# Expert tiles turned by SBUF transfers and VectorE squares instead of TensorE transposes

**Trace summary.** The page is one execution under the profiler, slowest core; times in us unless marked ns, Lnnn a source line. Parts: engine busy times, 40 slices in busy tenths (PEclk is TensorE's granted clock), DMA queues, the critical chain, the costliest instruction groups (busy, mean ns, idle before and its releaser), DMA issues.

```text
span 1009.3 us, 17631 instructions
## 1 busy us (share of the span) xinstructions
PE 984.3 (98%) x5968; PEld 852.7 (84%) x5969; DVE 495.3 (49%) x1003; ACT 435.1 (43%) x756; POOL 136.5 (14%) x171
## 2 busy tenths in 40 slices
PE   6999999999999999999999999999999999999995
PEld 5888888888888888898888988888888888888884
DVE  3653455455455456456366597554223424345553
ACT  2764444444543544534544546333223323335442
POOL 3012101001001001001000002021111211211210
PEclk9999999999999999999999999999999999999998
DMA  8523211112112012012021014146111212452830
GB/s 330 188 104 127 73 32 54 52 35 73 39 40 79 28 47 84 23 52 83 4 71 44 32 43 146 53 175 243 43 42 47 111 42 68 182 200 65 339 125 21
DMA packets 28774, 91.83 MB, mean 91 GB/s; under 512 B 4062, under 2 KB 4190, under 8 KB 23584
## 3 DMA queue, kind: packets, MB, share of 16 engines
q1 hardware_dynamic: 23904, 76.48, 21.4%
q0 software_dynamic: 4800, 14.42, 4.4%
HBM read 78.30 MB, written 13.89 MB: 91 GB/s over the span
## 4 chain that ended last, share of the span: by engine, by line
PE 90%; DVE 4%; ACT 2%; issue 2%; DMA 1%; DVEq 0%; POOL 0%; SPq 0%; ACTq 0%; POOLq 0%
PE ps L1357 25%; PE ps L1340 25%; PE ps L1446 16%; PE ps L1471 13%; PE ps L1253 3%; PE ps L1456 3%; PE ps L1261 2%; PE ps L1430 1%; PE ps L1278 1%; ACT W L692 1%; PE ps L1270 1%; DVE arena L859 1%; DMA arena<-x_rows,arena 1%; DMA arena<-table 1%; DVE W L1074 0%
## 5 line engine op out<-in xcount | busy, mean ns | idle before, releaser
L1357 PE MATMUL ps<-W,GS 128*128 128x512 f32 x1152 | 280.0, 396 | 1.8 <-DVE GS L848 1.8
L1340 PE MATMUL ps<-XS,W 128*128 128x384 f32 x1536 | 278.9, 336 | 2.1 <-DVE XS L811 1.6
L1340 PEld LDWEIGHTS ps<-XS,W 128*128 128x128 f32 x1536 | 269.4, 188 | 8.0 <-DVE XS L811 1.8
L1357 PEld LDWEIGHTS ps<-W,GS 128*128 128x128 f32 x1152 | 212.3, 188 | 51.0 <-issue 3.1
L1446 PE MATMUL ps<-W,XS 128*128 (+1 forms) x696 | 172.4, 397 | 2.4 <-DVE XS L1078 2.4
L844 DVE SCALAR_TENSOR_TENSOR arena<-ps,arena 128x384 f32<-128x384 f32 x128 | 71.1, 556 | 204.3 <-ACT arena L642 204.2
L1471 PE MATMUL ps<-W,XS 128*128 (+1 forms) x696 | 165.7, 393 | 1.2 <-DVE XS L1084 1.2
L638 ACT ACTIVATE arena<-ps 128x384 f32<-128x384 f32 x128 | 62.8, 490 | 221.7 <-PE ps L1340 189.0
L1446 PEld LDWEIGHTS ps<-W,XS 128*128 128x128 f32 x696 | 129.3, 190 | 29.7 <-issue 4.5
L1471 PEld LDWEIGHTS ps<-W,XS 128*128 128x128 f32 x696 | 128.5, 188 | 27.0 <-issue 1.4
L859 DVE CUSTOM_DVE_ANT_0 arena<-arena 128x512 bf16<-128x512 f32 x168 | 118.3, 743 | 0.0
(11 more groups left out here) (167 smaller groups left out, 591.9 us busy)
## 6 DMA issues: line engine op xcount, KB each, us to landing
arena<-w SPq DMA_DIRECT2D x32, 1024.0 KB, 6.3
arena<-kT SPq DMA_DIRECT2D x24, 256.0 KB, 2.9
arena<-qT SPq DMA_DIRECT2D x24, 256.0 KB, 3.3
arena<-v SPq DMA_DIRECT2D x24, 256.0 KB, 4.3
arena<-k SPq DMA_DIRECT2D x24, 256.0 KB, 4.4
x_rows<-arena SPq DMA_DIRECT2D x24, 256.0 KB, 4.9
arena<-w_out SPq DMA_DIRECT2D x4, 1024.0 KB, 5.0
arena<-w_in SPq DMA_DIRECT2D x3, 1024.0 KB, 5.0
```

What stands on the lines that cost most here:

```text
L1340: last = pe.matmul(ps_h[g % 2], w_in_s[a][:, g // 4, k_, (g % 4) * P:(g % 4 + 1) * P], xs[half][b][:, k_, :], start=(k_ == 0 and a + b == ...
L1357: last = pe.matmul(ps_x[s], GS[:, g % 2, a, s * P:(s + 1) * P], w_out_s[b][:, g, :], start=(g == 0 and a + b == 0), stop=(g == GF - 1 and ...
```

**Timings so far.**

| | us |
|---|---|
| median of 3 runs | 1009.94 (1009.11 to 1012.53) |
| the profiled execution | 1011.04 |
| span of its trace | 1009.3 |
| PE (TensorE matmul) busy | 984.3 (98%) |
| PEld (TensorE weight load) busy | 852.7 (84%) |
| DVE (VectorE) busy | 495.3 (49%) |
| ACT (ScalarE) busy | 435.1 (43%) |
| POOL (GpSimd) busy | 136.5 (14%) |
| DMA | 91.83 MB, mean 91 GB/s |

**Reference program.**

```python
# attn: y[t] = scale * q[t] @ state, state = gamma * state + outer(k[t], v[t]);  B, H, S, D = 4, 8, 768, 64
x = np.ascontiguousarray(attn_out.transpose(0, 2, 1, 3)).reshape(B * S, H * D)     # 3072 x 512
h = x @ moe_w_in                                                                   # 512 -> 2048
g = np.maximum(h, 0.0) + np.log1p(np.exp(-np.abs(h)))
x = g @ moe_w_out                                                                  # 2048 -> 512
logits = x @ w_gate                                                                # 8 experts
expert_idx = np.argmax(logits, axis=1)
probs = np.exp(logits - logits.max(-1, keepdims=True))
probs /= probs.sum(-1, keepdims=True) + 1e-09
gate_w = probs[np.arange(N), expert_idx]
for e in range(E):
    mask = expert_idx == e
    h = np.maximum(x[mask] @ w1[e], 0.0)                                           # 512 -> 1024
    out[mask] = gate_w[mask, None] * (h @ w2[e])                                   # 1024 -> 512
```

**Patch.** h is no longer transposed on TensorE. After the relu, ScalarE issues four DMAs from SBUF to SBUF; each moves one quarter of the 1024 columns of all 128 rows to one group of 32 partitions (`h_by_quarter`), 512 KB in all. VectorE then transposes that layout in 32 x 32 squares into PSUM (`h_transposed`), where ScalarE and VectorE take the high and the low part as before. From the fifth tile on, x is gathered by four indirect DMAs of 512-byte quarter rows (`gather`), and VectorE transposes the squares into PSUM (`tile_x_transposed`). The four early tiles keep a single gather and the TensorE transpose of x. The indices of the quarters are spread with four more matmuls and a few VectorE operations (`spread_lanes`, `spread_slots`, `late_slots`). The rows of w1 and w2 are reordered on input to match the new order of the contraction index. On VectorE, the operations on h of tile j+1 now come before the scaling of tile j.

```diff
@@ -126,6 +128,7 @@
 
         tx = [XS[:, 0, a, 0:KD * P] for a in range(2)]
         th = [XS[:, 1, a, 0:FE] for a in range(2)]
+        h_q = GS[:].bitcast(F32).rearrange("p b a t -> p (b a t)")[:, 0:FE]
 
 
         ARENA = 47 * 256
@@ -325,6 +339,22 @@
         def x_of(a, cols):
 
             return a[:, :, cols].rearrange("p (b k) t -> p b k t", b=2)
+
+        def by_quarter(a):
+
+            return a.rearrange("p (t k l) -> p k t l", t=QT, k=KD)
+
+        def x_pieces(a, t):
+
+            return blk(a, KD) if isinstance(t, int) and t < TA else by_quarter(a)
+
+        def tx_pieces(a, t):
+
+            return blk(a, KD) if isinstance(t, int) and t < TA else a.rearrange("p (k t l) -> p k t l", k=KD, t=QT)
+
+        def landed(t, i):
+
+            return 16 * (t // 2 + 1) if isinstance(t, int) and t < TA else 16 * (TA // 2) + 16 * QT * i
 
         def chunk_of(c6):
 
@@ -505,14 +535,26 @@
 
             bound = pool.to_reg(NTOK - 1)
             early_bound = pool.to_reg(EC * P - 1)
-
-            def gather(t, q):
-                pool.tensor_copy(src_c[q], src_i[:, bass.ds(t, 1)]).then_inc(s_ic, 1)
+            quarter_bound = pool.to_reg(NTOK * QT - 1)
+            x_quarters = x_rows.rearrange("n (q f) -> (n q) f", q=QT)
+
+            def gather_early(t, q):
+                pool.tensor_copy(src_c[q], src_i[:, t:t + 1]).then_inc(s_ic, 1)
                 pool.wait_ge(s_ic, t + 1)
                 pool.sem_inc(s_turn, 1)
-                pool.indirect_dma_start(out=x_in[q], out_offset=None, in_=x_rows[0:EC * P, :] if isinstance(t, int) and t < TA else x_rows,
+                pool.indirect_dma_start(out=x_in[q], out_offset=None, in_=x_rows[0:EC * P, :],
                                         in_offset=bass.IndirectOffsetOnAxis(ap=src_c[q].bitcast(U32), axis=0),
-                                        bounds_check=early_bound if isinstance(t, int) and t < TA else bound, oob_is_err=False).then_inc(s_gx[q], 16)
+                                        bounds_check=early_bound, oob_is_err=False).then_inc(s_gx[q], 16)
+
+            def gather(t, q):
+
+                pool.tensor_copy(src_cq[:, q, :], src_q[:, bass.ds(t - TA, 1), :].rearrange("p o b -> p (o b)")).then_inc(s_ic, 1)
+                pool.wait_ge(s_ic, t + 1)
+                pool.sem_inc(s_turn, 1)
+                for b in range(QT):
+                    pool.indirect_dma_start(out=x_in[q][:, b * P:(b + 1) * P], out_offset=None, in_=x_quarters,
+                                            in_offset=bass.IndirectOffsetOnAxis(ap=src_cq[:, q, b:b + 1].bitcast(U32), axis=0),
+                                            bounds_check=quarter_bound, oob_is_err=False).then_inc(s_gx[q], 16)
 
             def scatter(t, q):
                 pool.wait_ge(s_y, t + 1)
@@ -537,12 +579,14 @@
 
             pool.wait_ge(s_src, 1)
             stored(EC // SUB)
-            gather(0, 0)
-            gather(1, 1)
+            gather_early(0, 0)
+            gather_early(1, 1)
             pool.wait_ge(s_idx, 1)
             pool.wait_ge(s_tx, 1)
-            gather(2, 0)
-            tile(0, 0)
+            gather_early(2, 0)
+            pool.wait_ge(s_tx, 2)
+            gather_early(3, 1)
+            scatter(0, 0)
             pool.wait_ge(s_tx, 3)
             pool.wait_ge(s_src, 2)
             stored(NBLK)
@@ -695,13 +739,22 @@
                 act.wait_ge(s_tx, t + 1)
                 if not (isinstance(t, int) and t == 0):
                     act.wait_ge(s_m1, 2 * t)
-                act.activation(tx[0], ps_tx, ACT.Copy).then_inc(s_uhi, 1)
+                act.activation(tx_pieces(tx[0], t), x_pieces(ps_tx, t), ACT.Copy).then_inc(s_uhi, 1)
 
             def relu(t, n):
                 act.wait_ge(s_m1, 2 * t + n + 1)
                 if not (isinstance(t, int) and t == 0):
+                    act.wait_ge(s_hq, 16 * QT * t)
+                act.activation(h_sb[:, n * 512:(n + 1) * 512], ps_h1[n], ACT.Relu).then_inc(s_relu, 1)
+
+            def h_by_quarter(t):
+
+                act.wait_ge(s_relu, 2 * t + 2)
+                if not (isinstance(t, int) and t == 0):
                     act.wait_ge(s_th, 2 * t)
-                act.activation(h_sb[:, n * 512:(n + 1) * 512], ps_h1[n], ACT.Relu).then_inc(s_relu, 1)
+                for b in range(QT):
+                    act.dma_start(h_q[b * QL:(b + 1) * QL, :].rearrange("i (a f) -> i a f", a=QT),
+                                  h_sb[:, b * FE // QT:(b + 1) * FE // QT]).then_inc(s_hq, 16)
 
             def h_high(t):
                 for n in range(2):
@@ -719,10 +772,12 @@
                 act.activation(xT_last[s], ps_xT[s], ACT.Copy).then_inc(s_lc, 1)
             relu(0, 1)
             tile_x_high(1)
+            h_by_quarter(0)
             exp_of(late_wide[0], 2)
             h_high(0)
             relu(1, 0)
             relu(1, 1)
+            h_by_quarter(1)
             tile_x_high(2)
             act.wait_ge(s_sel, 1)
             act.activation(slots.rearrange("p (c w t) -> p c w t", w=2, t=TT)[:, :, 0, :],
@@ -752,6 +807,7 @@
                 if ahead >= 1:
                     relu(j + 1, 0)
                     relu(j + 1, 1)
+                    h_by_quarter(j + 1)
                 if ahead >= 2:
                     tile_x_high(j + 2)
                 if refills and ahead >= 1:
@@ -1075,7 +1131,37 @@
 
             def tile_x_low(t):
                 dve.wait_ge(s_uhi, t + 1)
-                dve.tensor_tensor(tx[1], ps_tx, tx[0].bitcast(F32), ALU.subtract).then_inc(s_ulo, 1)
+                dve.tensor_tensor(tx_pieces(tx[1], t), x_pieces(ps_tx, t), tx_pieces(tx[0].bitcast(F32), t),
+                                  ALU.subtract).then_inc(s_ulo, 1)
+
+            def tile_x_transposed(t, q, i):
+
+                dve.wait_ge(s_ulo, t)
+                dve.wait_ge(s_gx[q], landed(t, i))
+                dve.transpose(ps_tx.rearrange("p (t k l) -> p t k l", t=QT, k=KD),
+                              x_in[q].rearrange("p (t l k) -> p t k l", t=QT, k=KD)).then_inc(s_tx, 1)
+
+            def spread_lanes():
+
+                done(dve.tensor_copy(lane32_i, iota))
+                done(dve.tensor_scalar(lane32_i, lane32_i, QL - 1, None, ALU.bitwise_and))
+                done(dve.tensor_copy(lane32_f, lane32_i))
+                for b in range(QT):
+                    dve.tensor_scalar(spread[:, b * P:(b + 1) * P], lane32_f, float(b * QL), tok, ALU.add, ALU.is_equal
+                                      ).then_inc(s_rep, 1)
+                done(dve.tensor_copy(quarter_i, tok))
+                done(dve.tensor_scalar(quarter_i, quarter_i, QL.bit_length() - 1, None, ALU.arith_shift_right))
+                done(dve.tensor_copy(quarter_f, quarter_i))
+                done(dve.tensor_scalar(quarter_f, quarter_f, -float(QT * P), None, ALU.add))
+
+            def h_transposed(t):
+
+                dve.wait_ge(s_hq, 16 * QT * t + 16 * QT)
+                for n in range(2):
+                    if not (isinstance(t, int) and t == 0):
+                        dve.wait_ge(s_tlo, 2 * t + n - 1)
+                    squares = h_q.rearrange("p (a k l) -> p a k l", a=QT, l=QL)[:, :, 4 * n:4 * n + 4, :]
+                    dve.transpose(ps_th[n].rearrange("p (k i a) -> p a k i", a=QT, i=QL), squares).then_inc(s_th, 1)
 
             def h_low(t):
                 for n in range(2):
@@ -1118,13 +1204,22 @@
                 sl = slots.rearrange("p (c w t) -> p c w t", w=2, t=TT)
                 dve.tensor_tensor(sl[:, :, 1, :], by(sel, TT), inner(chunk1, TT), ALU.mult).then_inc(s_sl, 1)
 
+            def late_slots():
+
+                dve.wait_ge(s_pi, 1)
+                dve.tensor_copy(inv_b, ps_inv).then_inc(s_invb, 1)
+
             def late_indices():
 
                 inv = by(ps_inv, TT)
-                dve.wait_ge(s_pi, 1)
+                rows = ps_spread.rearrange("p (b w t) -> p b w t", b=QT, w=2)
+                row3 = by(row_f, TT)
+                dve.wait_ge(s_rows, 1)
+                done(dve.tensor_scalar(row3, rows[:, :, 1, :], float(QT * P), quarter_f, ALU.mult, ALU.add))
+                done(dve.scalar_tensor_tensor(row3, rows[:, :, 0, :], float(QT), row3, ALU.mult, ALU.add))
+                dve.tensor_scalar(src_q[:].rearrange("p t b -> p b t"), row3, 0.0, None, ALU.max).then_inc(s_src, 1)
                 done(dve.tensor_scalar(f32s[0], inv[:, 1, :], float(P), -float(P), ALU.mult, ALU.add))
                 done(dve.tensor_tensor(f32s[0], f32s[0], inv[:, 0, :], ALU.add))
-                dve.tensor_scalar(src_i[:, TA:TJ], f32s[0], 0.0, None, ALU.max).then_inc(s_src, 1)
                 done(dve.tensor_scalar(f32s[1], inv[:, 1, :], 0.0, 2.0 * NTOK, ALU.is_equal, ALU.mult))
                 dve.tensor_tensor(dst_i[:, TA:TJ], f32s[1], f32s[0], ALU.add).then_inc(s_idx, 1)
 
@@ -1165,21 +1260,27 @@
 
             tile_x_low(0)
             tile_x_low(1)
+            spread_lanes()
             dve.wait_ge(s_lg, 1)
```

(110 more changed lines are left out.)

**Estimate beforehand.** The prediction took TensorE to set the pace in the expert stage. From 1010 us it took 36 us of transposes and added 9 for changes of expert, 3 for the first tile and 2 for the last: 988 us, range 974 to 1020.

**Effect.** The edit cost 4.1% of the run time.

The changed kernel takes 1052.85 us (median of 4 runs, 1050.73 to 1054.47) against 1011.24 us of the kernel before: a ratio of 1.041 with a 95% interval of 1.038 to 1.044. It is 4.1% slower. The prediction was 988 us.

The account below looks back on a forecast made before the run.

Parts of the forecast that it names:

- for six or seven changes of expert: Expert stage: h's longer way not always fitting beside weight loads or behind a VectorE split, 1 to 2 us each, 9 us.
- The two mechanisms that it named: At changes of expert: h's way beside 1 MB weight loads of 6.3 us, or behind a weight split on VectorE.
- does not always fit: h's way, 8 to 9 us, was said not always to fit beside weight loads or behind a VectorE split.
- The room in a quiet tile: From first-layer end until TensorE needs h: 8 to 9 us of work in 10.9 us, 2 us to spare.
- The transposes taken away: TensorE's h transposes of 29 tiles (0.87 us each) and x transposes of 25 (0.44 us each), saving 36.2 us.
- the 5 us: Longer way of h at the ends: 3 us lost in the first tile, about 2 us more in the last.
- The other side that was named: Slower transfer or transposes of h: every tile waits 1.5 us, every expert change 4 us; 61 us, 1040 us; slower 0.18.

**Why the prediction was wrong.**

**The main cause.** Turning h by transfer and squares makes its way to the second layer 9.7 us long, and 10.3 us with VectorE's scaling behind it, in a period of 10.9 us. At a change of expert the weight splits stand ahead of the squares in one tile, and the loads that they set free run beside the transfer in the next; the period has no room for either, and TensorE stops. With weight loads and splits cut to a sixteenth (most weights are then left out) the changed kernel takes 980.3 us; with both as they are, 1052.9 us. So the work at changes of expert costs it 72.6 us. It costs the kernel before 4.3 us (1011.2 against 1006.9 us with the same cuts). The 26.6 us that the change gains without that work do not pay for it: 41.6 us slower in all.

**The step that failed.** The prediction added, over the kernel before, "for six or seven changes of expert" 1 to 2 us each, 9 us. The two mechanisms that it named were there, a load beside the transfer and a split ahead of the squares, but the term measured 72.6 - 4.3 = 68.3 us, over seven times as much. Four things were left out or sized too low:

- The transfer beside a load of weights: 10.4 to 11.9 us after the last issue, against 3.4 to 4.3 us with light loads. The prediction had 4 us and "does not always fit". With only the loads lightened the kernel took 1025.1 us, 28 us less.
- The splits: ScalarE's takes 3.7 us and VectorE's, which follows it half by half, 4.5 us, and the squares come behind both. In one such tile the chain from the second relu to the second layer was 15.1 us long and the stall 4.25 us, though the squares did not wait for their data at all. With only the splits shortened the kernel took 1035.2 us, 18 us less.
- The room in a quiet tile. The prediction had 8 to 9 us of 10.9, with 2 us to spare; the trace has 10.3 us and 0.4 us to spare. ScalarE issues the four transfers one after the other, 2.6 us in all, so the transfer took 6.4 us from the first issue to the squares where 4 us were put down, and the scaling of y, 0.7 us, was not counted. This alone stops nothing, and a kernel with a way 1.4 us shorter took 1052.0 us. But the 2.6 us of issues also stand ahead of ScalarE's split.
- The clock. Behind eleven waits of 2.7 to 6.1 us the second-layer matmuls of a tile took 7.2 to 8.6 us instead of 5.7, 24.9 us in all; between 955 and 960 us the granted clock was 0.50, the 1.2 GHz level, directly after 4.3 us of idle TensorE. The Trainium skill says the same in "TensorE: Matmul & The Clock Gate", Part 1: idle time sends the engine to 1.2 GHz; this trace agrees. The prediction had no such term, and it adds 24.9 us to 54.8 us of waits, almost half as much again.

**The sum by the traces.** The transposes taken away: -36.2 us. TensorE's waits in the expert stage: 54.8 us against 4.1 us, so +50.7. The slower second-layer matmuls behind waits: +24.9. That is +39.4. One half of a first layer behind a wait of 2.6 us took 4.6 us instead of 2.9, +1.7, and the expert stage of the changed kernel's profiled execution began 2.0 us later. Together 43.1 of the 43.4 us by which the spans differ.

**What was right.** The 36.2 us come off. In a tile without a change of expert the way of h fits: a second layer starts 10.9 us after the last one, without a stall. For the rest the prediction had 36 - 5 = 31 us of gain, the 5 us being lost in the first and the last tile; measured with loads and splits cut in both kernels it is 26.6 us. That the changed kernel so cut takes 980.3 us, next to 1010 - 36 + 5 = 979, is in part luck, as the same cuts also take 4.3 us from the kernel before. The parts were not right either: the first tile's second layer did not wait for h at all, a wait of 2.8 us for x's low part came in an early tile instead, and the last tile waited 6.2 us, 4.5 more than before, where 2 were put down, with a second layer of 7.3 us behind it. These are misses of a few us; the term for changes of expert decided the sign.

**The other side that was named.** The prediction's way to a slower time, 1040 us, had a transfer of 7 us or transposes of 1.5 us each, with 1.5 us of waiting in every tile and 4 us at each change of expert. Parts of it were near: the transfer took 6.4 us with its issues, and four stalls behind a split on VectorE were 4.2 to 4.3 us each. But no quiet tile waited, the h transposes on VectorE took 0.70 us each, four times two stalls came in tiles one behind the other, and the slower matmuls were in neither sum. That 1040 us lies near the measured time is chance: 43.5 of its 61 us are waits of every tile, which did not occur.

**The two parts.** With h by transfer alone and x as before the kernel took 1055.1 us; with x by quarter gathers alone 1013.1 us, where 11 us of x transposes should have come off. With light loads x alone took 1007.4 us. So x alone lost its whole gain, about half of it to the loads. The profiled execution of x alone showed 13.4 us of waits against 4.1 before, some of them ending with x's low part behind a weight split; it was the fastest of ten (1007.6 us, mean clock 0.996), and what made the other nine longer, at 0.990 to 0.993, shows in no trace of that kernel.

**Order and packets are not the cure.** Moving both splits behind h took the wait for y from 44.2 to 5.2 us and made the kernel slower, 1067.7 us: the splits then held up x (45.9 us of waits of the first layer), and second-layer matmuls waited 17.0 us for weights. Moving the first-layer split alone, with light loads, gained 8 us of the 45 that were left. In every run ScalarE's splits stayed behind its four issues, so a better order there is not excluded. Loads in rows of 2 KB instead of 8 KB gained 10 us (1043.1), and 15 us with short splits (1020.6 against 1035.2). The Trainium skill ("DMA: Bandwidth & Descriptors", Queues, rings and completion order) has each DMA engine take packets from its queues in turn. That fits a small transfer that gets slower beside a large one, as here (10.4 to 11.9 us against 3.4 to 4.3 us). It does not tell how the bytes of the two and the turns share the delay, and the runs leave it open.

**What to carry to other kernels.**

When work moves off the engine that sets the pace, compare the new way's length with the period in the busiest stretch, not in the usual one: here 10.3 us in 10.9 us left nothing for a 4.5 us split in one tile and a 12 us transfer in the next. A cheap test is to run both kernels with the disturbing work cut away: it shows whether the change itself works (980.3 against 1006.9 us) before anyone tunes it. In this kernel, with TensorE at 98%, a stall of a few us cost its own length and then on average half of that again in slow matmuls (24.9 us behind 48.3 us of waits), so saved transposes must be weighed against new waits at that price.

**What the runs showed of the hardware.**

- A transfer of 128 KB inside SBUF takes ScalarE's queue about 0.62 us to issue (four in some 2.6 us); a load of 1 MB in 8 KB rows takes SyncE's queue 0.34 us.
- VectorE's squares of 128x512 float32 into PSUM took 0.70 us for h, which is read in rows, and 1.11 us for x, which is read with every fourth element; both write PSUM. Lines of the changed kernel from 740 to 1040 us (form: count, then busy us and mean ns):

```profile
L1164 DVE STREAM_TRANSPOSE ps<-GS 128x512 f32<-128x512 f32 x42 | 27.7, 704 | 54.1 <-DMA GS<-arena 54.1
...
L1141 DVE STREAM_TRANSPOSE ps<-arena 128x512 f32<-128x512 f32 x21 | 23.3, 1111 | 14.8 <-issue 10.5 <-DMA arena<-x_rows,src_cq 4.3
```

- Each of the four quarter gathers takes GpSimd about 1.0 us, as long as a whole gather took before (1046 ns); that engine's busy time rose from 136.5 to 235.0 us without holding anything up in quiet tiles.
- The same 512 KB moved in 3.4 to 4.3 us after the last issue with the loads light, and in 10.4 to 11.9 us beside full loads of weights.
- A busy DMA share need not mean a high rate. While h moved in 1 KB rows in a quiet tile, with quarter gathers of x beside it, the DMA share was 0.85 at 113 GB/s; with loads in 8 KB rows beside them it was 1.00 at 382 GB/s (952 to 955 us). The quiet stretch (us, PE, PEld, DVE, ACT, POOL busy, then clock, DMA share, GB/s):

```profile
756.40:760.10 3.70, 3.70 (x18) 3.05 (x17) 0.69 (x1) 0.60 (x1) 2.86 (x3) 1.00 0.85 113
```
